# Attention, routed experts and a gated layer on one core: the turn of k and of the factors moves ahead of two score tiles in odd attention steps, and ScalarE's third exponential moves behind two copies

### What is the reference?

```python
scores = scale * np.matmul(q, k.transpose(0, 1, 3, 2))
cum = np.cumsum(np.maximum(s, 0.0), axis=-1)
bias = -(cum[:, :, :, None] - cum[:, :, None, :])
scores = np.where(causal, -1e9, scores + np.minimum(bias, 0.0))
scores = scores - np.max(scores, axis=-1, keepdims=True)
attn = np.exp(scores)
attn = attn / (np.sum(attn, axis=-1, keepdims=True) + 1e-09)
x = np.matmul(attn, v)              # heads joined: 2304 tokens x 512
x = moe(x)                          # 8 experts, the best two per token
out = (sigmoid(x @ w_gate) * (x @ w_val)) @ w_out
```

### What does the change do?

In odd steps TensorE runs `turn_heads()` (the turn of the factors and of k) between the second turn of probabilities and the third score tile, and no longer behind the fourth. ScalarE runs its third exponential behind `r_copy()` and `high(0)`, and no longer ahead of them. Nothing is added or removed, and even steps stay as they are.

```diff
@@ ScalarE, odd steps
                     copy(0)
                     exp(1)
                     copy(1)
-                    exp(2)
                     r_copy()
                     high(0)
+                    exp(2)
                     copy(2)
                     high(1)
                     exp(3)
@@ TensorE, odd steps
                     score_tile(1)
                     turn_probs(0)
                     turn_probs(1)
+                    turn_heads()
                     score_tile(2)
                     score_tile(3)
-                    turn_heads()
                     turn_probs(2)
                     turn_probs(3)
                     score_tile(4)
```

### What does the profiler show before the change?

One profiled execution on the slowest core, in us unless ns is written; L12 is line 12 of the kernel. 1 busy time (PEld: TensorE's weight loads), 2 busy tenths in 40 slices (PEclk: granted clock), 3 DMA queues, 4 the chain that ended last, 5 costly groups with the idle time before them and its releaser, 6 DMA issues.

```text
span 1267.9 us, 23613 instructions
## 1 busy us (share of the span) xinstructions
PE 1235.0 (97%) x7378; PEld 1075.0 (85%) x7379; DVE 493.5 (39%) x900; ACT 490.2 (39%) x1068; POOL 367.6 (29%) x415
## 2 busy tenths in 40 slices
PE   8899999999999999999999999899999999999998
PEld 7677777788888888888888888799999999999997
DVE  7689998544050605141424070522131322213111
ACT  5688887533333334333343333312122121221211
POOL 4224443224453534454444473310010100100000
PEclk9899999989999999999999999999999999999999
DMA  4734342553243663424242411301010100100000
GB/s 102 200 85 102 88 94 52 175 177 85 78 137 99 215 206 109 129 86 145 70 149 78 137 50 34 108 18 59 1 51 25 50 25 0 50 25 0 25 1 25
DMA packets 102953, 106.06 MB, mean 84 GB/s; under 512 B 70666, under 2 KB 70816, under 8 KB 102876
## 3 DMA queue, kind: packets, MB, share of 16 engines
q1 hardware_dynamic: 85372, 68.56, 18.2%
q0 software_dynamic: 7280, 20.86, 6.1%
q10 hardware_dynamic: 10256, 16.06, 3.6%
HBM read 84.47 MB, written 22.81 MB: 85 GB/s over the span
## 4 chain that ended last, share of the span: by engine, by line
PE 86%; DVE 6%; issue 3%; DMA 1%; ACT 1%; SPq 1%; DVEq 0%; ACTq 0%; POOL 0%; POOLq 0%
PE PB L1721 10%; PE PB L1722 10%; PE PB L1720 10%; PE PD L1720 9%; PE PD L1722 9%; PE PD L1721 9%; PE PA L1722 4%; PE PA L1720 4%; PE PA L1721 4%; PE PC L1755 3%; PE PC L1551 3%; PE PA L1728 1%; PE PB L1609 1%; DVE Q L1147 1%; DVE probT L1157 1%
## 5 line engine op out<-in xcount | busy, mean ns | idle before, releaser
L1385 DVE CAST WX<-raw 128x1024 fp32r<-128x1024 f32 x56 | 54.2, 967 | 275.2 <-DMA raw<-in_moe_w 275.2
L829 POOL TENSOR_TENSOR hsTl<-hsT,hsTh 128x512 fp32r<-128x512 f32 x84 | 124.3, 1502 | 113.0 <-ACT hsT L1055 113.0
L1428 DVE TENSOR_TENSOR gv<-sig,PB 128x384 f32<-128x384 f32 x72 | 39.9, 555 | 298.8 <-PE PB L1722 298.7
L1720 PE MATMUL PB<-WX,xsTh 128*128 x344 | 138.1, 402 | 2.0 <-POOL xsTl L820 1.5
L1722 PE MATMUL PB<-WX,xsTl 128*128 x344 | 135.3, 393 | 0.0
L1721 PE MATMUL PB<-WX,xsTh 128*128 x344 | 135.3, 393 | 0.0
L1720 PE MATMUL PD<-WX,hsTh 128*128 x336 | 135.2, 402 | 0.0
L1722 PE MATMUL PD<-WX,hsTl 128*128 x336 | 131.6, 392 | 0.0
L1721 PE MATMUL PD<-WX,hsTh 128*128 x336 | 130.9, 390 | 0.0
L1093 ACT ACTIVATE sig<-PA 128x384 f32<-128x384 f32 x72 | 35.4, 492 | 186.9 <-PE PA L1722 186.9
L900 ACT ACTIVATE prob<-scores,nmax 128x128 f32<-128x128 f32 (+4 forms) x160 | 95.7, 599 | 25.8 <-DVE nmax L1178 24.3
(11 more groups left out here) (266 smaller groups left out, 2654.3 us busy)
## 6 DMA issues: line engine op xcount, KB each, us to landing
raw<-in_moe_w SPq DMA_DIRECT2D x28, 1024.0 KB, 5.2
y_d<-ys ACTq DMA_DIRECT2D x43, 256.0 KB, 2.7
out<-fin SPq DMA_DIRECT2D x18, 256.0 KB, 2.2
RT<-r_d SPq DMA_DIRECT2D x30, 144.0 KB, 3.0
qin<-in_q SPq DMA_DIRECT2D x32, 128.0 KB, 2.4
vin<-in_v SPq DMA_DIRECT2D x32, 128.0 KB, 2.4
raw<-in_moe_w ACTq DMA_DIRECT2D x4, 1024.0 KB, 10.0
x_d<-xtok SPq DMA_DIRECT2D x8, 512.0 KB, 3.3
```

Of the source, the lines that this page charges most:

```text
L829: nc.gpsimd.tensor_tensor(hsTl[:, cols], hsT[:, cols], hsTh[:, cols].bitcast(F32), ALU.subtract).then_inc(hTl_done, 1)
L1385: nc.vector.tensor_copy(high, source).then_inc(w_high, 1)
L1428: nc.vector.tensor_tensor(gv[:, :], sig[:, :], PB[:, 512 * (f % 2):512 * (f % 2) + GN], ALU.mult).then_inc(gv_done, 1)
L1720: pe.matmul(acc, hi, w_hi, start=first, stop=False)
```

### What were the times without the change?

| | us |
|---|---|
| three runs | 1265.48, 1269.68, 1270.16 |
| median | 1269.68 |
| the profiled execution's own time | 1269.59 |
| its span | 1267.9 |
| 20 to 100 us: PE, DVE, ACT busy | 70.57, 61.05, 60.20 of 80 |
| 100 to 200 us: PE, DVE, ACT busy | 94.55, 89.53, 84.98 of 100 |

### Did it help?

About level: a run takes 0.34% less time than it did.

| | before | after |
|---|---|---|
| median | 1269.07 us (7 runs, 1265.48 to 1271.83) | 1264.4 us (7 runs, 1262.85 to 1266.85) |
| ratio, 95% interval | | 0.9966 (0.995 to 0.9982) |
| profiled execution: span | 1267.9 us | 1262.3 us |
| mean granted TensorE clock | 0.993 | 0.999 |

The kernel became faster by 4.7 us (0.34%), where 6.9 us slower was forecast and 1271.5 us was the lower end of the range.

What follows compares the result with a forecast made beforehand. A loop through VectorE's last probability copy and TensorE's turn and score tiles was taken to set the pace; 15 x 0.46 = 6.9 us, 1269.7 + 6.9 = 1276.6 us. Forecast 1276.5 us, range 1271.5 to 1281.

Steps and rivals of the forecast that it cites:

- The turn of the factors and of k is put ahead of the third score tile and costs 0.66 us of TensorE's time there.: TensorE in attention: both turns, 0.11 + 0.55 = 0.66 us, delay score tile 2 from 156.85 to 157.51 us.
- 0.19 us of it comes back, 0.46 us per odd step is left, 6.9 us in all.: VectorE's 0.19 us idle ahead of the fourth tile is taken up; 15 steps x 0.46 = 6.9 us slower.
- VectorE can't use the earlier k: ScalarE gets k earlier, but VectorE's low part of k stands behind the output's scaling, so no gain.
- a step without the weight conversion: Such steps lose 0.4 to 0.45 us, as 0.18 us idle ahead of VectorE's fourth tile is taken up.
- The reorder on ScalarE is worth about nothing.: ScalarE's third exponential comes about 1 us later, yet the fifth tile's reduction and next step's turn find it ready.
- ScalarE's exponential released the third tile, so the delay may be taken up there, while the earlier high part of k shortens a wait further on.: Strongest way to not slower: later scores absorbed at ScalarE's exponential, earlier k helps; time stays 1269 us; no separate chance.
- Fifteen steps alike, and nothing else moves.: 15 steps turn k in the changed order, each 0.46 us slower; later score tile 4 and weighing add nothing.

### Why was the prediction wrong?

The main cause of the measured outcome, 4.7 us faster, is a single wait near the start that the forecast never looked at. In step 7 VectorE scales the first pair's output with factors that come back from DRAM while 4 MB of expert weights are being loaded; before, it waited 4.94 us for them, and TensorE then worked for a while at the lower clock (granted 0.66 from 50 to 60 us). With the changed order it waited 0.99 us. With that wait taken out (the first pair's output multiplied by a constant in place of its factors), the kernel before fell from 1269.28 to 1261.83 us, while the changed kernel stayed where it was (1264.23 against 1264.4 us). With the new order in steps 3 and 5 alone the time was 1262.69 us, with the new order everywhere else 1269.95 us.

- *The turn of the factors and of k is put ahead of the third score tile and costs 0.66 us of TensorE's time there.* Right: VectorE began on that tile 1.70 us after the turn of the second probability tile, and 1.04 us before.
- *0.19 us of it comes back, 0.46 us per odd step is left, 6.9 us in all.* The direction was right and the size wrong: 0.21 us per pair of steps was left (132.52 us for ten pairs, against 130.39). This term was mis-sized because the fourth tile can follow the third 0.48 us after its start (0.63 had been counted), and because VectorE's low part of k had waited 0.14 us for ScalarE's high part: it began 0.81 us behind the start of the output's scaling before and 0.67 after. The forecast had said that VectorE can't use the earlier k. A small slip of the sum stands beside this: in a step without the weight conversion the same count gives 0.66 - 0.18 = 0.48 us, and not 0.4 to 0.45.
- *The reorder on ScalarE is worth about nothing.* This step failed. With TensorE's half alone the kernel took 1276.57 us, 12 us more than with both, and 0.68 us more per pair than before; the pairs make about 6 of the 12 us, and the rest is open. The third exponential waits for a tile that now comes later, and in ScalarE's old list the copy of the factors and the high part of k stood behind it. The forecast time of 1276.5 us is that of this half change. That the two agree is partly chance, as the forecast took the loss per odd step as 0.46 us and the half change loses 0.68.
- *ScalarE's exponential released the third tile, so the delay may be taken up there, while the earlier high part of k shortens a wait further on.* This was the way given for a time that is not slower, and only its second half happened: the 0.66 us reached VectorE whole, and the high part gave back 0.14 us. That the time did not rise is not due to it.
- *Fifteen steps alike, and nothing else moves.* This is the step that failed most, and by which the time ended on the other side: the wait for the first pair's factors stood in the sum at nothing. One step is unlike the others: the first scaling, whose factors meet the weight transfer. Taking ScalarE's copy of the factors as zero, the scaling was wanted at 14.08 us and could begin at 19.02 before; after, it was wanted at 15.70 and could begin at 16.69. So 1.62 us of the 3.95 us came from the earlier copy. The other 2.33 us came from an earlier return, and why it was earlier is open. The third exponential now stands between that copy and the request for the weights, so the factors were requested 1.28 us behind the weights and no longer 2.99. But with TensorE's half of the change alone they were requested 2.93 us behind the weights and the scaling could still begin at 17.01 us, close to the 16.69 of the full change. So the order of the requests is not shown to be the reason.

The sum by the runs: taking the wait away is worth 7.5 us in the old order and 0.2 us in the new one, and the new order costs 2.4 us with the wait out of both. 2.4 - 7.5 + 0.2 = -4.9 us, where -4.7 was measured. Such differences add up by the way they are made; what they show is that the change gains only while the wait is there to be shortened.

That the weight transfer makes the wait is shown too: in the old order, with half of the weights requested one pair of steps later, the kernel took 1262.04 us, 6.6 us less, and the first scaling began 13.87 us after ScalarE's copy of the factors and not 19.02. The Trainium skill ("DMA: Bandwidth & Descriptors", section "Queues, rings and completion order") says that SyncE's and ScalarE's queues each have one ring on each of the same 16 DMA engines, and no engines of their own. The traces fit that: while ScalarE's queue carried the weights (DMA share 0.97 from 35 to 50 us) the factors on SyncE's queue took 12.97 us, and 2.9 us later on.

One part of the difference between the two profiles is not the change's. The kernel before ran at a mean granted clock of 0.72 from 22 to 28 us, 1.6 us lost by the next copy of probabilities; the kernel after did not. But the same stretch came in the changed kernel without the wait (0.72), whose first steps are those of the kernel after, and not in the kernel before without the wait (1.00). It follows neither order in these eight profiles, and the same holds for shorter ones between 260 and 280 us. The medians show the clock too: the changed kernel's seven runs had a mean granted clock of 0.9977, the kernel before 0.9942 in 19 runs and 0.9955 in 14. At some 0.8 us for 0.001, as the runs of one kernel give it, 2 to 3 of the 4.7 us go with the clock (an estimate). The low stretch behind the wait, 10 us at 0.66, makes 0.0027 of such a mean, so it would be enough for this.

### What carries over to other kernels?

Before summing a per-step cost, look for the step that is unlike the others: a large transfer that starts once can make one small round trip through DRAM several times longer, and a small gain there may outweigh a loss in every other step. An in-order engine's list has to be judged together with the engine that feeds it: the move on ScalarE that seemed free decided whether the move on TensorE cost 0.68 us or 0.21 us per pair. And where a gain turns out to be such a wait, attack the wait itself: old order with the split load, or the new order in two steps alone, was about 2 us faster than the change (1262.04 and 1262.69 against 1264.4 us; not timed against each other).

### What was unexpected on the hardware?

- Two broadcast loads of 144 KB each took 12.97 us next to 4 MB on the other queue, and 2.9 us (a median, from issue to landing) without it.
- The wait of 4.94 us cost more than itself: TensorE made 24 small matmuls behind it in 2.83 us where the chain of waits has 1.60 us for 24 of them one pair of steps later.
- The requests themselves cost ScalarE time: behind its four weight requests it began its next operation 2.15 us late in the kernel before and 2.67 us late after, and the profile names nothing else that it waited for.
- Executions of one kernel differed by several microseconds with their granted clock: of the kernel before, the one at 0.999 took 1264.28 us and those at 0.991 and 0.992 between 1269.86 and 1273.25 us. By these figures the fastest execution can't have had the low clock that followed the wait in the profile: 10 us at 0.66 alone bring the mean of a span of 1268 us down to 0.997. So the wait of 4.94 us need not have been the same in every execution. A difference of 0.3% needs more than one profile of each kernel.
